# Router logits computed with tokens on the partitions, and block means loaded two groups later

### What is the reference?

```python
# attention: B=4, H=8, S=768, D=64; block 32, window 16
k_sum = k.reshape(B, H, nb, block, D).max(axis=3)
v_sum = v.reshape(B, H, nb, block, D).mean(axis=3)      # "block means"
...
a = softmax(concat([masked local scores, scores to k_sum + log(block)]))
out = np.matmul(a, np.concatenate([v, v_sum], axis=2))
# x: 3072 tokens x 512; first router
logits = x @ w_gate                                     # 512 x 8
# every expert takes exactly N/E = 384 tokens, by falling logit
...
out[mask] = np.maximum(x[mask] @ w1[e], 0.0) @ w2[e]
# then a second layer with skip, argmax and gate
```

### What does the change do?

The product for the logits is turned round. `xT` is now the weight (128 tokens at a time), and the router's matrix is the moving side, padded with zero columns to 128. Six tiles of 128 tokens write to `LG`, eight columns apart, each over its own eight columns and the 120 behind them, where it adds zeros; the first one of a batch covers all 168 columns and starts the sum. The result has tokens on the partitions, so the move to `lgT` on ScalarE and the transposes are gone, and VectorE reads `LG` directly, in group 2 of the next batch and no longer in group 4.

Two things in the order also change. The block means of the next batch are reduced on VectorE in groups 2, 5, 8 and 11 of a batch (before: 2, 5, 7, 8, and in later batches 1, 2, 4, 7). The DMA that loads a pair's block means is issued by ScalarE in the third group of the pair ahead, and no longer in its first.

```diff
-        wg1 = sb("wg1", [128, KC, 32])
-        lgT = sb("lgT", [3 * 32, S // 3])
+        wg1 = sb("wg1", [128, KC, WIDE + E * (TB - 1)])
...
-        LGP = LG[:, S // 3:S // 3 + TB * 32]
+        LGP = LG[:, 0:TB * E]
...
-            def evac_logits(b):
-                act.wait_ge(s["logit_mm"], b + 1)
-                a.activation(lgT[:, :], LG[0:96, 0:S // 3], ACT.Copy).then_inc(s["lgT_ready"], 1)
...
-                if n >= NG * HP and n % (NG * HP) == 3:
-                    evac_logits(n // (NG * HP) - 1)
-                if n % NG == 0 and 2 <= n // NG + 1 < U:
+                if n % NG == NG - 1 and 2 <= n // NG + 1 < U:
                     load_block_means(act, n // NG + 1)
             evac_o(GROUPS - 1)
-            evac_logits(B - 1)
...
             def logits_in(b):
-                dve.wait_ge(s["logit_tr"], b + 1)
-                ve.tensor_copy(LM[:, TB * b:TB * b + TB, :].rearrange("p (k i) e -> p k i e", k=3),
-                               LGP.rearrange("p (i k e) -> p k i e", k=3, e=32)[:, :, :, 0:E]).then_inc(s["logit_in"], 1)
+                dve.wait_ge(s["logit_mm"], b + 1)
+                ve.tensor_copy(LM[:, TB * b:TB * b + TB, :], LGP.rearrange("p (t e) -> p t e", e=E)) \
+                    .then_inc(s["logit_in"], 1)
...
-                b, at = divmod(n, NG * HP)
-                when = (2, 5, 7, 8) if b == 0 else (1, 2, 4, 7)
-                if b + 1 < B and at in when:
-                    block_means(b + 1, when.index(at))
-                if n >= NG * HP and n % (NG * HP) == 4:
+                if n % NG == 2 and n // (NG * HP) + 1 < B:
+                    block_means(n // (NG * HP) + 1, n // NG % HP)
+                if n >= NG * HP and n % (NG * HP) == 2:
                     logits_in(n // (NG * HP) - 1)
...
-                for k in range(3):
-                    at = S * b + S // 3 * k
-                    ins = mm(LG[32 * k:32 * k + 32, 0:S // 3], wg1[:, hp, :], xT[:, hp, at:at + S // 3],
-                             start=(hp == 0), stop=(hp == HP - 1))
+                for t in range(TB):
+                    cover = hp == 0 and t == 0
+                    wide = WIDE + E * (TB - 1) if cover else WIDE
+                    ins = mm(LG[:, E * t:E * t + wide], xT[:, hp, S * b + 128 * t:S * b + 128 * t + 128], wg1[:, hp, 0:wide],
+                             start=cover, stop=(hp == HP - 1 and t == TB - 1))
...
-            def logit_rows(b):
-                pe.wait_ge(s["lgT_ready"], b + 1)
-                for i in range(TB // 3):
-                    ins = tr(LGP[:, 96 * i:96 * i + 96], lgT[:, 128 * i:128 * i + 128], ident[0:96, 0:96])
-                ins.then_inc(s["logit_tr"], 1)
...
-                if n >= NG * HP and n % (NG * HP) == 4:
-                    logit_rows(n // (NG * HP) - 1)
             times_v(GROUPS - 1)
             logits(U - 1)
-            logit_rows(B - 1)
```

More of the change, by code:

```diff
@@ L228, in banded_attention_two_moe_layers @@
             recip_ready norm_done sum_eps gaps_ready prob_tr prob_evac pv_done o_evac xr_tr xr_evac x_st0 x_st1 x_st2 x_st3
-            logit_mm lgT_ready logit_tr logit_in v_ready v_tr cnt_ready cnt_mm tau_diag tau_mm expert_ready expert_read rows_ready base_mm slot_ready
+            logit_mm logit_in v_ready v_tr cnt_ready cnt_mm tau_diag tau_mm expert_ready expert_read rows_ready base_mm slot_ready
             onehot_ready blk_ready id_mm idp_ready ids_ready tok_c
```

### Where does the old version spend its time?

One profiled execution on the slowest core, in us unless ns is written; L12 is line 12 of the kernel. 1 busy time (PEld: TensorE's weight loads), 2 busy tenths in 40 slices (PEclk: granted clock), 3 DMA queues, 4 the chain that ended last, 5 costly groups with the idle time before them and its releaser, 6 DMA issues.

```text
span 891.9 us, 15455 instructions
## 1 busy us (share of the span) xinstructions
PE 839.0 (94%) x5124; PEld 549.6 (62%) x5124; DVE 465.3 (52%) x2118; ACT 213.9 (24%) x674; POOL 220.4 (25%) x321
## 2 busy tenths in 40 slices
PE   4889898797899999999999999999999999999997
PEld 4768786685345454554545455555768686777775
DVE  8779886777777676767677676070460000000000
ACT  4557675410102021211212121211101110101110
POOL 4668984001030210203030210203022121211111
PEclk8999999899999999999999999999999999999999
DMA  7998962435070614316070623465789988988870
GB/s 216 268 232 238 224 170 42 166 134 209 1 272 24 233 63 163 132 56 216 24 265 30 217 78 126 169 221 185 277 308 313 345 310 311 326 324 326 318 292 16
DMA packets 69270, 174.77 MB, mean 196 GB/s; under 512 B 6064, under 2 KB 10672, under 8 KB 69216
## 3 DMA queue, kind: packets, MB, share of 16 engines
q1 hardware_dynamic: 54600, 143.99, 48.2%
q0 software_dynamic: 6960, 21.69, 7.0%
q10 hardware_dynamic: 7656, 8.36, 3.1%
HBM read 149.19 MB, written 23.59 MB: 194 GB/s over the span
## 4 chain that ended last, share of the span: by engine, by line
PE 73%; DVE 16%; DMA 5%; issue 3%; POOL 2%; ACT 1%; SPq 1%; DVEq 0%; POOLq 0%
PE bank L1318 15%; PE bank L1332 15%; PE bank L1442 14%; PE bank L1453 14%; DVE junk L925 5%; DMA vw<-vs 2%; PE bank L1194 2%; PE bank L1216 2%; PE bank L1203 2%; PE bank L1391 2%; DMA kc<-in_kT 2%; PE bank L1307 1%; PE bank L1468 1%; PE bank L1431 1%; PE bank L1481 1%
## 5 line engine op out<-in xcount | busy, mean ns | idle before, releaser
L1318 PE MATMUL bank<-xgT,W 128*128 128x384 f32 x512 | 182.3, 497 | 0.6 <-ACT xgT L695 0.6
L1332 PE MATMUL bank<-W,hT 128*128 128x512 f32 x384 | 179.2, 602 | 0.0
L925 DVE TENSOR_SCALAR_CACHE_REDUCE junk<-Vt,cand 128x192 bf16<-128x192 f32 x376 | 136.1, 410 | 4.8
L1442 PEld LDWEIGHTS bank<-x2T,W 128*128 128x128 f32 x1152 | 131.4, 192 | 7.9 <-issue 7.9
L1442 PE MATMUL bank<-x2T,W 128*128 128x128 f32 x1152 | 131.9, 275 | 0.0
L1453 PE MATMUL bank<-W,h2T 128*128 128x512 f32 x288 | 126.6, 592 | 0.4 <-ACT h2T L762 0.4
L1082 DVE SCALAR_TENSOR_TENSOR o<-bank,gate,x 128x512 f32<-128x512 f32 x18 | 13.4, 750 | 211.6 <-PE bank L1453 211.6
L1318 PEld LDWEIGHTS bank<-xgT,W 128*128 128x128 f32 x512 | 89.5, 191 | 50.5 <-issue 5.7
L1332 PEld LDWEIGHTS bank<-W,hT 128*128 128x128 f32 x384 | 66.8, 190 | 58.4 <-issue 56.5
L1453 PEld LDWEIGHTS bank<-W,h2T 128*128 128x128 f32 x288 | 53.3, 190 | 60.9 <-issue 60.9
L653 ACT ACTIVATE pr<-bank,nmx 128x120 f32<-128x120 f32 x192 | 66.7, 361 | 36.2 <-DVE nmx L829 30.9
(11 more groups left out here) (268 smaller groups left out, 1005.1 us busy)
## 6 DMA issues: line engine op xcount, KB each, us to landing
W<-in_moe_w SPq DMA_DIRECT2D x52, 2048.0 KB, 9.2
vw<-in_vwin SPq DMA_DIRECT2D x16, 576.0 KB
qc<-in_qT SPq DMA_DIRECT2D x16, 384.0 KB, 8.5
kc<-in_kT SPq DMA_DIRECT2D x16, 384.0 KB, 9.3
vb<-in_vblk SPq DMA_DIRECT2D x16, 384.0 KB, 8.1
x_rows<-xr SPq DMA_DIRECT2D x24, 256.0 KB, 2.2
y_rows<-yb ACTq DMA_DIRECT2D x24, 256.0 KB, 2.0
vw<-vs ACTq DMA_DIRECT2D x14, 144.0 KB
```

Of the source, the lines that this page charges most:

```text
L925: ins = ve.tensor_scalar(junk[:, c, :], Vt[:, :], cand[:, c:c + 1].bitcast(fp32), 0.0, ALU.is_ge, ALU.add, accum_out=cnt[:, c:c + 1])
L1318: ins = mm(HB[r % 2][:, 0:CAP], w1[:, c, 128 * r:128 * r + 128], xgT[:, c, :], start=(c == 0), stop=(c == KC - 1))
L1332: ins = mm(YB[j % 2][:, :], hT[:, r, 128 * j:128 * j + 128], w2[:, r, :], start=(r == 0), stop=(r == FC - 1))
L1442: ins = mm(HB2[h][:, 128 * c:128 * c + 128], W1[:, par, k * F + at:k * F + at + 128], x2T[par][:, k, :], start=(k == 0), stop=(k == KC - 1))
```

### How fast was the old version?

| what | value |
|---|---|
| time, median of 3 | 894.55 us |
| profiled execution, its time and span | 893.67 us, span 891.9 us |
| PE, whole kernel | 839.0 us busy, 94% |
| DVE, ACT, POOL, whole kernel | 465.3, 213.9, 220.4 us busy |
| granted TensorE clock, mean | 0.985 |
| logit matmuls (L1229), 96 | 10.6 us busy, mean 406 ns |
| transposes of the logits (L1237), 8 | 1.4 us busy |
| move of the logits on ACT (L666), 4 | 1.5 us busy |
| last logit matmul starts, logits in `LM` (L845) starts | 155.30 us, 156.85 us |

### What did the forecast say?

It took TensorE as the limit in the steady attention stage and DMA before about 60 us. 894.6 + 10 (wider logit product) + 10 (later block-means load), less 1 (evener VectorE), made about 914 us, range 902 to 932.

### Did it help?

The edit cost 0.88% of the run time.

| kernel | median, us | runs | ratio to the kernel before, 95% interval |
|---|---|---|---|
| before | 894.11 | 4 | |
| changed | 901.83 (900.97 to 902.87) | 4 | 1.0088, 1.0064 to 1.0111 |

The change makes the kernel slower by 7.7 us. The forecast had the side right, but its 914 us put the loss at 19 us, and the time lies just under the range of 902 to 932.

What follows compares the result with a forecast made beforehand.

Steps and rivals of the forecast that it cites:

- The sign of the forecast: Whole kernel: slower, 914 us; chances: slower 0.93, within 0.2% 0.03, faster 0.04.
- both of its terms: Attention stage: the wider logit product, about +10 us, and the later load of the block means, +10 us.
- 12 passes at 0.12 us each: Logit step: 12 matmuls of 128 columns, priced from the score matmuls, 1.5 us; 0.9 us more per pair, 14 for 16.
- early pairs that hide theirs: First three or four head pairs: TensorE waits for DMA there, so most of their added work hides, about 3 us.
- under 1 us of transposes: Attention batches: the two transposes per batch go, saving under 1 us in all.
- a shorter end: End of the attention: the trip over ScalarE and back goes, saving about 1 us on the path.
- a landing of 6 to 7 us against a lead of some 5 us: Block-means load, issued two groups ahead: waits of 1 to 2 us in some of twelve later pairs, +10 us.
- queueing behind them, as the forecast supposed: Old early block-means issue: older queue partly drained for a later one; if landing is unchanged, about 892.5 us, faster 0.04.
- The evener reductions on VectorE: Block-means reductions on VectorE: spread more evenly, may give back 1 us.

### Why the forecast had the side right and the size wrong

**The main cause.** Two things make the change slower. The turned logit product takes more of TensorE, 1.34 to 1.40 us per head pair and not 0.57, and it alone costs 0.31 to 0.33% (measured on two chips, intervals from 0.12 to 0.54%), about 3 us. The new order of the block means costs the larger part: the changed kernel is 0.79 to 0.88% over the kernel before, so 4 to 5 us are left for the order. On one chip the changed kernel took 904.01 us and the new logits alone 898.10. The late issue of the load brings this in: new logits with the late issue and the old places of the reductions took 906.94 us on that chip. On another chip the late issue added only 1.7 us (902.36 for 900.66) with overlapping intervals, so that it costs is shown, its size is not.

The sign of the forecast was no luck, for both of its terms have the sign that the runs show. Both are too large: 10 us and 10 us were forecast, 3 us and 4 to 5 us measured. The traces tell where (us; "new" stands for the new logits, steps are the logit steps of the 16 head pairs):

| trace | first to third step | third to fourteenth | fourteenth to `LM` | from the first value product to `LM` |
|---|---|---|---|---|
| before | 19.96 | 88.36 | 10.89 | 134.87 |
| late issue only, old logits | 18.42 | 90.62 | 9.76 | 135.49 |
| new alone, two executions | 17.87, 17.64 | 93.52, 93.51 | 10.93, 10.94 | 138.39, 137.77 |
| new, late issue, two executions | 22.93, 18.85 | 93.49, 93.51 | 10.93, 12.51 | 142.69, 140.83 |
| changed, two executions | 18.10, 19.08 | 93.94, 93.72 | 10.93, 12.50 | 139.04, 141.44 |

**The logit step: price right, share on the path wrong.** The forecast took 12 passes at 0.12 us each, 1.5 us for 0.57, so 14 us for 16 pairs; measured were 1.34 to 1.40. It then took off 3 us for early pairs that hide theirs, under 1 us of transposes and 1 us for a shorter end, and came to 10 us. The new logits alone cost 3. Its mis-sized terms are these. Between the third and the fourteenth step they cost 5.2 us and not 0.9 for each of eleven pairs. Where TensorE runs back to back, the distance of two pairs grew by 0.67 us (7.54 to 8.21), as the step is 0.77 us longer but the transposes ahead of it take 0.49 us and no longer 0.58; in pairs that had short waits before, it grew by less. The pairs between the first and the third step, which the forecast let hide their own added work, give back 2 us more than that. And the end of the attention is no shorter: from the start of the last logit matmuls to the copy into `LM` it took 1.55 us before and 1.64 after, since the longer product uses up what the trip over ScalarE had cost.

**The clock: a term that the forecast did not have.** In the trace of the kernel before, TensorE waited 3.23 us for the block means and then ran from 52.65 to 56.40 us at a granted clock of 0.57. Its next value product came 3.75 us later, against 2.28 us with the new logits alone, where the wait was 1.32 us and the clock stayed at 1.00. That is 1.5 of the 2 us. The last but one pair also ran at the lower clock before (0.50 from 152 to 154 us), and at the upper one with the new logits: 10.89 us and 10.93 us look like hidden work, but old logits at the upper clock took 9.76 us in the execution with the late issue only. Over whole executions the mean granted clock is 0.982 for the kernel before (25 and 15 executions on two chips) and 0.987 and 0.986 for the new logits alone. Time multiplied by the missing share of the clock gives 16 us and 11 to 12 us, so by this estimate up to 4 or 5 us of the added work is paid by the better clock; it is an upper bound, for idle time at the lower clock costs nothing.

The old form ran three strips of 32 columns of the array side by side: six passes of some 0.40 us each in a step of 0.57. Both forms pass 1536 moving columns per head pair (6 x 256 and 12 x 128), and the new one, one weight at a time, takes 2.4 times as long. The Trainium skill, "TensorE: Matmul & The Clock Gate", Part 3 on packing small matmuls, states 2.38 times for three such column tiles with 512 moving columns. The trace agrees that they overlap; it has no run of the strips one by one, and the new form also loads wider weights.

**The load of the block means: the wait was put at the wrong pairs.** The forecast took a landing of 6 to 7 us against a lead of some 5 us, and so 1 to 2 us of wait in some of the twelve later pairs, 10 us. The landing was right for one load only, the first one that was moved: 6.82 us, while DMA was at its limit, with 1.55 us of wait. For the thirteen later loads of that trace the last packet ended 2.5 to 4.3 us after the issue, and PE waited for three of them, 0.4 to 0.8 us each. Between the third and the fourteenth step the changed kernel took 0.2 to 0.4 us more than the new logits alone, where 10 us were forecast. The late issue costs between the first and the third step instead: 18.10 to 22.93 us in four executions, against 17.64 and 17.87 with the early issue. In the longest of them TensorE waited 3.49 us and then ran at the lower clock from 45.45 to 52 us. The early issue had hardly used its longer lead. It went out 0.07 us behind the first of SyncE's large loads and took 12.41 us, so part of its time was queueing behind them, as the forecast supposed. The evener reductions on VectorE, forecast to give back 1 us, gave nothing back that could be told beside the new logits, and beside the old ones they cost 15.6 us.

**What the forecast didn't see: the border of a batch.** The new places put the last quarter of the block means into the last group of a batch, so at each of three borders the load is issued right before SyncE's next loads, of 0.6 to 1.7 MB. With the old logits and this order the kernel took 912.27 us, 1.8% over the kernel before, and PE stood 4.80, 4.75 and 3.79 us at the borders. In the changed kernel the longer logit step lies between the two issues and gives the small load 0.88 us of head start in place of 0.20 to 0.27, and at the third border it lands in 3.15 us and not in 5.58. This was tested: 0.7 us of useless matmuls in that place, with the old logits, took the kernel from 912.27 to 903.64 us; the same matmuls one group away from it led to 920.93. Part of what the wider product costs is so returned by the wait that it takes away, and neither half of the change can be priced alone: the late issue alone was not told from no change (1.0016, 0.9989 to 1.0042).

The Trainium skill, "DMA: Bandwidth & Descriptors", section "Issuing engines are not separate DMA queues", states that transfers from different engines interleave on the same 16 DMA engines. The runs agree: a load on ScalarE's queue took 2.9 us or 6.5 us, by whether SyncE's loads came 0.96 or 0.27 us behind it.

**What stays open.** The new logits with the late issue measured 0.60% on one chip and 1.25% on another, with intervals that end at 0.88 and begin at 0.94, so the same kernel differs between chips by as much as some of the parts. The traces of the changed kernel have the end of the attention at 160.83 and 165.32 us, and the first of them is no later than that of the new logits alone (160.82 us). Of the 5.0 us between the changed kernel and the new logits alone on one chip, the pairs up to the third step account for 1.4 us, a later start of the stage for 1.4 and the lower clock in the last but one pair for 1.6. That the last two come from the order is not shown: the kernel before ran its last but one pair at the lower clock too, and another execution of the changed kernel did not. Only 8 of the 128 moving columns of the new product carry logits, and a run with fewer columns was not made, so whether the price of the step can be avoided is open. The new places together with the old early issue were not tried: as the code reads, ScalarE would wait in group 9 for means that are made in group 11, and VectorE would wait for ScalarE before it got there.

### What carries over to other kernels?

Price added work by what the distance of two periods can grow, stretch by stretch, and not by the count of periods: of 13 us of added matmuls 3 us showed in the time. Compare the granted clock of the two traces in each stretch before you say that work was hidden; some of it may only have met a better clock. Before a small load is moved, look at what other transfers are issued in the microseconds around it; here its place among them decided its landing more than its lead did. A change of several parts can hold a part that is harmful alone and is covered by another, so undo them one at a time before saying which pays.

### What did the runs show of the hardware?

- At the borders of the batches a load of 144 KB landed in 2.9 to 3.2 us when it was issued 0.88 to 0.96 us ahead of SyncE's loads, and in 5.6 to 6.6 us when 0.20 to 0.27 us ahead, which is inside the 0.79 us that its own issue takes. With 576 KB behind it the late ones took 5.58 and 5.88 us, with 1.7 MB 6.4 to 6.6 us.
- A head start is not enough: issued 3.56 us ahead of the next of SyncE's loads, but 3.3 us behind the last of those before, the same load took 5.33 us.
- The same load landed in 9.5 to 12.4 us when it was issued together with these loads while DMA was at its limit, and in 6.8 to 8.8 us when it was issued two groups later in the early stretch (20 to 60 us).
- In the run with the old logits, the late issue and the new places, the value product took 1.12 us and not 0.69 after the waits of 3.79 to 4.80 us at the three borders, and the granted clock was 0.50 in the 3.3 us that followed; over 66 to 146 us it was 0.89, where without such waits it was 1.00. So a long wait of TensorE can cost more than its own length. The length alone does not decide when the clock falls: in the same run the value product behind a wait of 3.97 us took 0.69 us, and in the run with 0.7 us of useless matmuls between the logit step and the value product one behind 2.10 us took 1.12.
